# Router and experts in one block, the first tile's product ahead of the second tile's turn, the carried phase added by one VectorE instruction

## What was changed

The block of the router is dissolved into that of the experts: its instructions stand at the head of each engine's program, and what used to be ordered by the end of the block is ordered by the semaphores `known` and `first_hi`. On TensorE the first tile's product (`up(0, 0)`) comes ahead of the second tile's turn, and ScalarE and VectorE follow in that order. VectorE splits the first tile right after the low part of w1, and takes the low part of w2 after the second tile's split. In the attention one VectorE instruction multiplies and adds the carried phase, in place of two on GpSimd. The diff, cut to its core:

```diff
@@ -353,13 +353,6 @@
                     pool.tensor_tensor(tan[:], aim[:, f % 2], rinv[:], ALU.mult).then_inc(tan_done, 1)
                 if valid(2 * it - 5):
                     update(2 * it - 5)
-                if f is not None and f >= 2:
-                    pool.wait_ge(s_carry[f % 2], (f // 2) * 16)
-                    pool.tensor_scalar(carry[:, f % 2], carry[:, f % 2], -TURN, None, ALU.mult).then_inc(scaled, 1)
-                    pool.wait_ge(scaled, f)
-                    pool.wait_ge(phi_done, f + 1)
-                    row = phi[0:1].rearrange("p u c -> p (u c)")
-                    pool.tensor_tensor(row, row, carry[:, f % 2], ALU.add).then_inc(carried, 1)


         @block.vector
@@ -507,6 +500,11 @@
                     dve.tensor_tensor(kt[:, m % 2], kt[:, m % 2], Rinv[:], ALU.mult).then_inc(qk_done, 1)
                 if valid(a):
                     mask(a, 0)
+                if f is not None and f >= 2:
+                    dve.wait_ge(s_carry[f % 2], (f // 2) * 16)
+                    dve.wait_ge(phi_done, f + 1)
+                    row = phi[0:1].rearrange("p u c -> p (u c)")
+                    dve.scalar_tensor_tensor(row, carry[:, f % 2], -TURN, row, ALU.mult, ALU.add).then_inc(carried, 1)
                 if m is not None:
                     dve.wait_ge(cs_done, m + 1)
                     dve.wait_ge(qk_done, 2 * m + 2)
@@ route() is gone; its statements move into experts() @@
...
@@ experts(), gpsimd @@
+            for i in range(2):
+                pool.wait_ge(x_out[i], NTOK // P // 2 * 16)
+            pool.wait_ge(rows_known, 1)
+            for r in range(AHEAD):
+                pool.indirect_dma_start(out=xg[:, r], out_offset=None, in_=x_rows,
+                                        in_offset=bass.IndirectOffsetOnAxis(ap=slots.gather[:, r:r + 1], axis=0)
+                                        ).then_inc(s_g[r], 16)
+            pool.wait_ge(known, 2)
             tiles(pool, step)
             for p in range(2):
                 pool.wait_ge(s_s[p], 16 * ((NTILE - p + 1) // 2))
@@ experts(), tensor @@
+            pe.wait_ge(hot, 1)
...
+            ins.then_inc(mapped, 1)
+            pe.wait_ge(known, 1)
             turn_x(0, 0)
+            up(0, 0)
             turn_x(1, 1)
-            up(0, 0)
             tiles(pe, step)

         def half_of(t, n):
@@ experts(), scalar @@
+            act.wait_ge(s_w1[0], 16)
+            act.activation(w1s[HI][:, 0], wbuf1[:, 0], ACT.Copy).then_inc(first_hi, 1)
+            act.wait_ge(s_w2[0], 16)
+            act.activation(w2s[HI][:, 0], wbuf2[:, 0], ACT.Copy).then_inc(first_hi, 1)
             hi_of_x(0, 0)
+            relu(0)
             hi_of_x(1, 1)
-            relu(0)
+            act.wait_ge(known, 2)
             tiles(act, step)

@@ experts(), vector @@
...
+            dve.wait_ge(mapped, 1)
+            link(dve.tensor_scalar(sl[:], psM[:, 0:NG], float(P), io_q[:], ALU.mult, ALU.add))
+            dve.tensor_tensor(slots.gather[:], sl[:], psM[:, NG:2 * NG], ALU.add).then_inc(rows_known, 1)
+
+            link(dve.tensor_tensor(ge[:], wide(io_g[:], E), inner(end[:, 1:E + 1], NG), ALU.is_ge))
+            link(dve.tensor_reduce(te[:], ge[:], AX.X, ALU.add))
+            link(dve.tensor_scalar(te[:], te[:], float(E - 1), None, ALU.min))
+            dve.tensor_copy(slots.tile_expert[:], te[:]).then_inc(known, 1)
+            dve.wait_ge(first_hi, 1)
+            dve.tensor_tensor(w1s[LO][:, 0], wbuf1[:, 0], w1s[HI][:, 0], ALU.subtract).then_inc(w1_lo, 1)
+            lo_of_x(0, 0)
+            link(dve.tensor_tensor(sl[:], sl[:], psM[:, NG:2 * NG], ALU.add))
+            link(dve.tensor_scalar(is_pad[:], sl[:], float(NTOK), None, ALU.is_ge))
+            link(dve.tensor_tensor(is_pad[:], is_pad[:], io_gp[:], ALU.mult))
+            link(dve.tensor_tensor(slots.scatter[:], sl[:], is_pad[:], ALU.add))
+
+            dve.memset(sl[:, 0:1], 1.0)
+            link(dve.tensor_tensor(sl[:, 1:NG], te[:, 1:NG], te[:, 0:NG - 1], ALU.not_equal))
+            link(dve.tensor_scalar(is_pad[:], te[:], float(E - 1), None, ALU.is_lt))
+            link(dve.tensor_tensor(sl[:], sl[:], is_pad[:], ALU.mult))
+            dve.scalar_tensor_tensor(slots.tile_next[:], te[:], 1.0, sl[:], ALU.add, ALU.mult).then_inc(known, 1)
+            relu(0)
+            lo_of_x(1, 1)
+            dve.wait_ge(first_hi, 2)
             dve.tensor_tensor(w2s[LO][:, 0], wbuf2[:, 0], w2s[HI][:, 0], ALU.subtract).then_inc(w2_lo, 1)
-            lo_of_x(0, 0)
-            lo_of_x(1, 1)
-            relu(0)
+            dve.wait_ge(known, 2)
             tiles(dve, step)


@@ -1703,10 +1663,6 @@
                 w1_lo, w2_lo = sem("w1_lo_ready"), sem("w2_lo_ready")

                 staged, parts = (wbuf1, wbuf2, s_w1, s_w2), (w1s, w2s, w1_lo, w2_lo)
-                xg = split.enter_context(nc.sbuf_tensor("xg", [P, 4, DM], F32))
-                first = xg, [sem(f"gathered{r}") for r in range(4)]
-                route(nc, router, slots, staged, parts, x_rows, x_out, first)
-

                 stage = [wbuf1[:, h].rearrange("p k f -> p (k f)")[:, 0:KD * FF].rearrange("p (k f) -> p k f", k=KD)
                          for h in range(2)]
@@ -1719,7 +1675,7 @@
                         sp.wait_ge(split, n)
                         sp.dma_start(stage[j], w.rearrange("(k p) f -> p k f", p=P)).then_inc(s_c[j], 16)

-                experts(nc, x_rows, y_rows, w1, w2, staged, parts, ident, slots, router, first, ffn_weights)
+                experts(nc, x_rows, x_out, y_rows, w1, w2, staged, parts, ident, slots, router, ffn_weights)
         ffn(nc, y_rows, out, stage, s_c, ident, slots.gate)
```

More of the change, by code:

```diff
@@ L119, in gated_attention @@
         lm_done, ze_done, l_done = sem("log_magnitude_done"), sem("eps_over_magnitude_done"), sem("log_gate_done")
-        phi_done, scaled, carried = sem("phase_done"), sem("carry_scaled"), sem("carry_added")
+        phi_done, carried, filled = sem("phase_done"), sem("carry_added"), sem("consts_filled")
         th_made, l_made = sem("turns_made"), sem("log_decay_made")
@@ L329, in _ @@
             pool.memset(causal[:], 1.0)
-            pool.memset(causal_turn[:], 1.0 / TURN).then_inc(scaled, 1)
-            pool.wait_ge(scaled, 1)
+            pool.memset(causal_turn[:], 1.0 / TURN).then_inc(filled, 1)
+            pool.wait_ge(filled, 1)
             pool.affine_select(out=causal[:], in_=causal[:], compare_op=ALU.is_ge, fill=0.0, base=0,
@@ L797, in _, with load_expert, experts @@
                 ins.then_inc(logits_made, 1)
[L800 to L809, removed]
+def load_expert(eng, w1, w2, e, wbuf1, wbuf2, s_w1, s_w2):
+    eng.dma_start(wbuf1[:, e % 2], w1[e].rearrange("(k p) f -> p k f", p=P)).then_inc(s_w1[e % 2], 16)
+    eng.dma_start(wbuf2[:, e % 2], w2[e].rearrange("(c p) d -> p c d", p=P)).then_inc(s_w2[e % 2], 16)
+def experts(nc, x_rows, x_out, y_rows, w1, w2, staged, parts, ident, slots, router, then_load):
+    E, DM, F = w1.shape
+    KD, FC = DM // P, F // P
+    HB = F // BANK
+    NTILE = slots.tiles
+    CB = BANK // P
     wbuf1, wbuf2, s_w1, s_w2 = staged
     w1s, w2s, w1_lo, w2_lo = parts
-    xg, s_g = first
+    RING = 4
+    AHEAD = RING
+    NTOK = slots.tokens
+    NI, NG = router.ss.shape[1], slots.gather.shape[1]
+    SPAN = 6
     io_e, io_p, io_g, io_i, io_0, io_q, io_gp = (router.io_e, router.io_p, router.io_g, router.io_i, router.io_0,
@@ L821, in sem @@
             return ctx.enter_context(nc.semaphore(name))
-        t3, mx = sb("t3", [P, NI, E]), sb("mx", [P, NI])
+        t3, best = sb("t3", [P, NI, E]), sb("best", [P, NI])
         onehot, incl = sb("onehot", [P, E, NI], BF16), sb("incl", [P, E, NI], BF16)
@@ L831, in route @@
         ge, te = sb("ge", [P, NG, E]), sb("te", [P, NG])
[L833 to L929, removed]
-            dve.tensor_copy(slots.tile_expert[:], te[:])
-            dve.wait_ge(w1_hi, 1)
-            dve.tensor_tensor(w1s[LO][:, 0], wbuf1[:, 0], w1s[HI][:, 0], ALU.subtract).then_inc(w1_lo, 1)
-            link(dve.tensor_tensor(sl[:], sl[:], psM[:, NG:2 * NG], ALU.add))
-            link(dve.tensor_scalar(is_pad[:], sl[:], float(NTOK), None, ALU.is_ge))
-            link(dve.tensor_tensor(is_pad[:], is_pad[:], io_gp[:], ALU.mult))
-            link(dve.tensor_tensor(slots.scatter[:], sl[:], is_pad[:], ALU.add))
-            dve.memset(sl[:, 0:1], 1.0)
-            link(dve.tensor_tensor(sl[:, 1:NG], te[:, 1:NG], te[:, 0:NG - 1], ALU.not_equal))
-            link(dve.tensor_scalar(is_pad[:], te[:], float(E - 1), None, ALU.is_lt))
-            link(dve.tensor_tensor(sl[:], sl[:], is_pad[:], ALU.mult))
-            link(dve.scalar_tensor_tensor(slots.tile_next[:], te[:], 1.0, sl[:], ALU.add, ALU.mult))
-            dve.wait_ge(w2_hi, 1)
@@ L947, in load_expert @@
-def load_expert(eng, w1, w2, e, wbuf1, wbuf2, s_w1, s_w2):
-    eng.dma_start(wbuf1[:, e % 2], w1[e].rearrange("(k p) f -> p k f", p=P)).then_inc(s_w1[e % 2], 16)
```

(77 more changed lines are left out.)

## The computation

```python
# attention: B, H, S, D = 4, 8, 768, 48
for t in range(S):
    ar, ai = (a_re_n[:, :, t, :, None], a_im_n[:, :, t, :, None])
    new_re = ar * S_re - ai * S_im
    new_im = ar * S_im + ai * S_re
    kv = np.einsum('bhd,bhe->bhde', k[:, :, t], v[:, :, t])
    S_re, S_im = (new_re + kv, new_im)
    y[:, :, t] = np.einsum('bhd,bhde->bhe', q[:, :, t], S_re)
...
# experts: N, D, E, F = 3072, 384, 8, 1024
expert_idx = np.argmax(logits, axis=1)
...
for e in range(E):
    mask = expert_idx == e
    h = np.maximum(x[mask] @ w1[e], 0.0)
    out[mask] = gate_w[mask, None] * (h @ w2[e])
...
# dense layer: d_ff = 768
h = np.maximum(np.maximum(x @ w1, x @ w2), x @ w3)
return (h @ w_out)
```

## Where the time went without the edit

| | |
|---|---|
| median of 3 runs | 964.33 us (962.84 to 964.49) |
| the profiled execution's own time | 965.89 us |
| its span | 964.2 us |
| attention | 0 to 298 us, TensorE busy 236.46 us |
| router, to the first tile's turn | 298 to 323.5 us, TensorE busy 2.71 us |
| experts | 323.5 to 624 us, TensorE busy 294.76 us |
| dense layer | 624 to the end, TensorE busy 314.13 us |
| granted TensorE clock in the four | 0.93, 0.52, 0.98, 0.97 |

### Profiler output for the unedited kernel

How to read it: one execution, slowest core, us unless ns; L and a number is a source line. 1 busy time by engine, 2 the same in 40 slices (tenths; PEclk the granted TensorE clock), 3 DMA queues, 4 the chain that set the end, 5 groups by cost and what they waited for, 6 DMA issues and landing times. The chain is left out here.

```text
span 964.2 us, 15449 instructions
## 1 busy us (share of the span) xinstructions
PE 848.1 (88%) x5232; PEld 746.0 (77%) x5233; DVE 477.8 (50%) x745; ACT 372.8 (39%) x583; POOL 172.4 (18%) x202
## 2 busy tenths in 40 slices
PE   1587998999883499999999999939999999999996
PEld 0376877888782389999999999827888888888886
DVE  4667788777666465356445532325333232333321
ACT  5777767777743153324432321232211111111110
POOL 4223333344210312212122221100000000000000
PEclk9789899899997599999999999979999999999999
DMA  8545555556540443344153411020101010100000
GB/s 176 113 82 100 119 105 100 115 106 156 161 117 18 153 175 108 108 171 174 38 179 131 147 34 41 26 73 1 34 17 50 17 49 16 49 8 25 8 25 33
DMA packets 171874, 80.96 MB, mean 84 GB/s; under 512 B 146292, under 2 KB 164604, under 8 KB 171816
## 3 DMA queue, kind: packets, MB, share of 16 engines
q1 hardware_dynamic: 167848, 68.00, 26.8%
q0 software_dynamic: 3968, 12.19, 3.8%
HBM read 64.38 MB, written 15.77 MB: 83 GB/s over the span
## 5 line engine op out<-in xcount | busy, mean ns | idle before, releaser
L1541 PE MATMUL fbank<-yT,wc 128*128 128x512 f32 x972 | 227.1, 392 | 3.1 <-DVE wc L1625 1.5
L1541 PEld LDWEIGHTS fbank<-yT,wc 128*128 128x128 f32 x972 | 181.0, 188 | 41.2 <-DVE wc L1625 2.5
L1079 PE MATMUL ebank<-w_part,xT 128*128 x558 | 137.4, 400 | 0.6 <-issue 0.6
L1108 PE MATMUL ebank<-w_part,hidT 128*128 x744 | 135.0, 336 | 2.5 <-DVE hidT L1193 2.5
L1108 PEld LDWEIGHTS ebank<-w_part,hidT 128*128 128x128 f32 x744 | 130.4, 188 | 5.4 <-issue 3.1
L1079 PEld LDWEIGHTS ebank<-w_part,xT 128*128 128x128 f32 x558 | 104.1, 191 | 22.1 <-issue 1.2
L1150 ACT ACTIVATE hidT<-ebank 128x512 fp32r<-128x512 f32 x62 | 33.8, 596 | 156.3 <-PE ebank L1093 156.3
L1527 PE MATMUL fbank<-wo,hm 128*128 128x384 f32 x432 | 81.4, 342 | 4.4 <-DVE hm L1595 2.2
L1527 PEld LDWEIGHTS fbank<-wo,hm 128*128 128x128 f32 x432 | 77.4, 191 | 7.3 <-DVE ob L1618 3.1
L1570 ACT ACTIVATE top<-fbank 128x512 f32<-128x512 f32 x36 | 21.5, 598 | 147.8 <-PE fbank L1541 147.8
L553 PE MATMUL bank<-QT,KT 96*128 96x128 f32 x384 | 57.9, 297 | 22.3 <-DVE score L371 20.7
(11 more groups left out here) (208 smaller groups left out, 1304.9 us busy)
## 6 DMA issues: line engine op xcount, KB each, us to landing
wbuf<-in_moe_w_dram SPq DMA_DIRECT2D x16, 1536.0 KB, 8.0
are<-in_a_re_dram SPq DMA_DIRECT2D x24, 192.0 KB, 3.4
aim<-in_a_im_dram SPq DMA_DIRECT2D x24, 192.0 KB, 3.6
qt<-in_q_dram SPq DMA_DIRECT2D x24, 192.0 KB, 3.6
kt<-in_k_dram SPq DMA_DIRECT2D x24, 192.0 KB, 3.6
vt<-in_v_dram SPq DMA_DIRECT2D x24, 192.0 KB, 3.5
x_rows<-xo SPq DMA_DIRECT2D x24, 192.0 KB, 2.6
yt<-y_rows SPq DMA_DIRECT2D x6, 768.0 KB, 4.7
```

The source lines that it names most:

```text
L1079: ins = pe.matmul(psH[b][:], xT[x_part][:, p, k], w1s[w_part][:, bass.ds(half, 1), k, b * BANK:(b + 1) * BANK].rearrange("p a f -> p (a f) ...
L1108: ins = pe.matmul(psY, hidT[h_part][:, c], w2s[w_part][:, bass.ds(half, 1), c].rearrange("p a d -> p (a d)"), start=n + c == 0, stop=n == ...
L1541: ins = pe.matmul(psU[f % 2][j][:], wc[a][:, j, k, f * P:(f + 1) * P], yT[b][:, p, k], start=n + k == 0, stop=n == 2 and k == KD - 1)
```

## On the chip

Faster: a run takes 1.1% less time than it did.

The changed kernel takes 954.11 us (median of 4 runs, 952.84 to 955.09) against 964.41 us for the kernel before (4 runs, 962.84 to 965.84). The ratio is 0.9887, with a 95% interval of 0.987 to 0.9904, so 9.3 to 12.5 us are saved. The time lies inside the forecast range. The two profiled executions differ by more, 12.8 us in span, because each is a single draw.

The account below looks back on a forecast made before the run. Attention was taken as bound by alternating VectorE and ScalarE, router to experts by a waiting chain, and all that follows by TensorE. 964.3 us less 7.8 for the hand-over and zero for the carry gave 956.5, range 953.5 to 960.5.

Parts of the forecast that it names:

- The hand-over from router to experts: Between router and experts: without the barrier and in the new order, about 7.8 us saved.
- The first tile lies in SBUF long before it is used: At the hand-over: first gather lands between 317.3 and 319.1 us, yet TensorE turns the tile only at 323.60.
- The product could start 7.6 to 9.4 us earlier: At the experts' start: first product at 319.3 to 321.1 us instead of 328.68, 7.6 to 9.4 us earlier.
- the second tile's turn behind the product: In the experts: this turn and its two copies, about 1.9 us, follow the product; 0.5 to 1 us given back.
- The low part of w2 falls under the turns and the second tile's product: In the experts: VectorE's 3.36 us for w2's low part run under the second tile's product, which doesn't need it.
- The carried phase: In the attention rounds: moving the carry's add from GpSimd to VectorE was put at zero, within 1 us.
- GpSimd, freed of its product, saves nothing on the path: In the attention rounds: relieving GpSimd of its multiply on the carry gains zero on the critical path.
- fit the gap: In attention: the added VectorE instruction, taken at 0.96 us, fits VectorE's 1.65 us idle time before ScalarE's wave.
- The rival: In attention: added instruction misses the gap, costing 9.6 us over ten rounds, about 966 us; slower by over 0.2%: chance 0.06.

## Looking back

### Why the prediction was right in total, and where it missed

The forecast was 956.5 us, and 954.11 us was measured. The total was within range, but one of its terms was wrong.

**The hand-over from router to experts was forecast at 7.8 us, and it is the main cause.** With router and experts in one block in the new order, and the carry left on GpSimd, the kernel took 955.41 us against 965.0 before: 8.8 us saved (7.0 to 10.6) of the 10.9 us that the whole change saves by its ratio. The parts of the step came out as follows.

- The first tile lies in SBUF long before it is used. This held. In the changed kernel TensorE turns it 3.35 us after the gather's issue, where it had been 9.42 us (314.18 to 323.60).
- The product could start 7.6 to 9.4 us earlier. It starts 8.63 us earlier, counted from the router's first instruction.
- Two things had held it, and both mattered. With the barrier (the end of the block, where all engines meet) taken away alone the kernel saved 4.3 us; with the order changed alone 3.3 us; with both 8.8 us. Without the barrier but in the old order, the tile is turned at 317.04 us and then its low part waits until 321.98, because VectorE spends 3.35 us on w2 first.
- I charged 0.5 to 1 us for the second tile's turn behind the product. In the traces the lead shrinks only by 0.3 us, from 8.63 at the first product to 8.33 at the end of the experts, but four traces with the hand-over of before differ there by 1.1, so the charge itself was not measured. The low part of w2 falls under the turns and the second tile's product, as forecast.

**The carried phase was forecast at nothing, and that step failed.** The sentence that failed is that GpSimd, freed of its product, saves nothing on the path. With the carried phase moved alone the kernel took 962.12 us against 965.0, 2.0 us saved (0.7 to 3.3). The added VectorE instruction took 0.94 us and did fit the gap, as forecast. What I overlooked is what GpSimd's multiply does to VectorE. The timeline of the eighth of the attention's rounds in the kernel before:

```profile
155.69 0.83 POOL L343 TENSOR_TENSOR state<-fresh,decay 96x384 f32<-96x384 f32 x1 [3.60 <-PE bank L574]
...
156.60 2.12 POOL L358 TENSOR_SCALAR carry<-carry 1x768 f32<-1x768 f32 x1
156.67 1.56 DVE L497 SCALAR_TENSOR_TENSOR logr<-lnr,rinv 128x768 f32<-128x768 f32 x1 [0.27 <-ACT rinv L293]
...
160.49 0.68 DVE L371 TENSOR_TENSOR score<-bank,causal 128x512 f32<-128x512 f32 x1
161.31 1.13 PE L553 MATMUL bank<-QT,KT 96*128 96x128 f32 x8 [2.50 <-DVE score L371]
...
163.60 1.06 PE L537 MATMUL bank<-ident,Qcs 128*96 128x128 f32 x4
...
169.69 0.55 DVE L465 TENSOR_SCALAR are<-are 128x768 f32<-128x768 f32 x1
```

And the same round in the changed kernel:

```profile
154.61 0.83 POOL L343 TENSOR_TENSOR state<-fresh,decay 96x384 f32<-96x384 f32 x1 [3.95 <-PE bank L572]
...
155.24 1.01 DVE L490 SCALAR_TENSOR_TENSOR logr<-lnr,rinv 128x768 f32<-128x768 f32 x1 [0.27 <-ACT rinv L293]
...
158.51 0.68 DVE L364 TENSOR_TENSOR score<-bank,causal 128x512 f32<-128x512 f32 x1
159.11 0.94 DVE L507 SCALAR_TENSOR_TENSOR phi<-carry,phi 1x768 f32<-1x768 f32 x1
159.34 1.13 PE L551 MATMUL bank<-QT,KT 96*128 96x128 f32 x8 [1.97 <-DVE score L364]
...
161.91 1.06 PE L535 MATMUL bank<-ident,Qcs 128*96 128x128 f32 x4
...
167.95 0.55 DVE L458 TENSOR_SCALAR are<-are 128x768 f32<-128x768 f32 x1
```

Before, GpSimd starts the multiply right behind its state update, 0.07 us ahead of VectorE's subtraction into logr, and the subtraction takes 1.56 us; now it takes 1.01. VectorE's mask (the line into score) then comes 3.27 us after the subtraction's start instead of 3.82, and TensorE waits 1.97 us for it instead of 2.50. In both kernels TensorE's four transposes after that wait take 1.06 us, against 0.60 before it: the granted clock is 0.50 there (163.60 to 164.70 us before, 161.90 to 163.00 after), the lower level of 1.2 GHz. Measured from the subtraction's start, the next round begins after 12.71 us instead of 13.02: 0.31 us saved in this round. In the rounds around it where the transposes stay at 0.60 us, both kernels need 21.47 to 21.49 us, with a subtraction of 1.55 us or of 0.96, so there the shorter subtraction gains nothing.

That the multiply costs the time was tested. With VectorE adding the carry and GpSimd still multiplying a spare row, the kernel took 965.99 us; with GpSimd's old add on spare rows in place of that multiply it took 963.94. Both carry 1.5 us of a late start that the edit itself made. Less these, nothing is left of the saving in the first, and all of it in the second.

How the multiply costs it is seen in part. A stretched subtraction is not always its work. In the kernel before, the subtraction took 1.54 to 1.56 us in six rounds; in four of them GpSimd's state update (0.83 us) stood 0.09 to 0.10 us ahead of it, and the changed kernel, which has no multiply, has two such rounds as well. The multiply matters where the state update has ended before the subtraction starts, as in the eighth round above. Without it the subtraction then takes 0.96 us, as in the seventh round of the changed kernel:

```profile
132.75 0.83 POOL L343 TENSOR_TENSOR state<-fresh,decay 96x384 f32<-96x384 f32 x1 [3.59 <-PE bank L572]
...
133.74 0.96 DVE L490 SCALAR_TENSOR_TENSOR logr<-lnr,rinv 128x768 f32<-128x768 f32 x1 [0.27 <-ACT rinv L293]
```

In the five traces with a multiply, seven rounds up to the eleventh are of this kind, and each lasted 21.80 or 21.81 us. In the three traces without one, five are, and each lasted 21.47 to 21.49. The round behind such a round with the multiply has the state update just ahead of its subtraction in all six cases up to the eleventh, and lasted 21.79 us in four of them and 23.46 or 23.47 in two. Where the multiply met the subtraction in the twelfth round (three traces, the kernel before among them), the rest of the attention took 63.05 to 63.07 us; in four of the other five it took 62.25 or 62.26. For the kernel before this makes an estimate of 0.3 us for the eighth round, 0.3 for the ninth (by 21.79 against 21.48) and 0.8 for the last rounds, 1.4 of the 2.0. It compares rounds of single traces, so that the stretched subtraction is the way in which the multiply costs them fits the traces but was not tested by itself.

The rest stays open, and so does the cause of the slowest rounds. They lasted 23.68 and 23.47 us before and 23.06 after, but over all eight traces they do not go with the multiply: one or two of 22.65 us and more in four of the five traces with it and none in the fifth, and one in each of the three without it. They differ from one execution of the same code to the next.

The Trainium skill, page "SBUF — State Buffer", section "Who interferes with whom", says that a VectorE instruction with two SBUF inputs contends with a GpSimd instruction that reads SBUF. The traces agree: the subtraction reads lnr and rinv, both in SBUF, and takes 0.96 us alone and 1.55 beside GpSimd's work. The Trainium skill, same page, section "Summary: rules for kernel authors", says that the second of the two to issue is fully blocked until the first has finished. The eighth round above does not show that: beside a multiply of 2.12 us that began first, the subtraction lost 0.6 us and ended before it. GpSimd's idle add comes close to it: when VectorE's instruction on the carried phase began, the add still had 1.15 us to run, and the instruction took 1.97 us instead of 0.94. GpSimd's spans in the profile are rough, though.

**The rival** that I named, the added instruction costing its full 0.96 us in ten rounds, did not come about: it took 0.94 us, and even at 1.96 us and more, beside GpSimd's idle add, the kernel lost nothing that can be seen.

### What to carry to other kernels

Where a barrier stands between two stages, look at when the data of the first item behind it has landed, and then at what each engine does ahead of that item. Taking the barrier away gave 4.3 us here, and moving one 3.35 us VectorE instruction and a turn behind the first product gave another 4.5 in the same place. And an engine that is off the critical path can still lengthen another's instructions: before calling its work free, compare the durations of its neighbours in rounds where it runs beside them and rounds where it doesn't. Then look at where the lengthened instruction stands: about 1 us more in VectorE's gap cost nothing here, while 0.6 us more ahead of the mask, for which TensorE waits, went with rounds up to 0.3 us longer.

### What the runs showed of the hardware

- VectorE's subtraction over 128x768 with two SBUF inputs takes 0.96 us alone, 1.01 to 1.30 where a GpSimd instruction that began 0.3 us or more ahead still overlaps its start, and 1.54 to 1.56 where one started 0.06 to 0.11 us ahead of it. That one can be the state update (96x384, 0.83 us) or a multiply on a single partition (1x768, 2.12 us).
- The order of starts seems to decide who pays. In the round of the kernel before that is shown above, GpSimd's add began 0.07 us behind VectorE's product into kt (159.62 us, 0.94 us long) and left that at its usual length, while the add took 2.55 us against 1.81 in another round. Where GpSimd's idle add began 0.86 us ahead of VectorE's instruction on the carried phase, that instruction took 1.97 us instead of 0.94.
- The same attention code ended at 298.05, 298.94, 299.49 and 299.72 us in four profiled executions, a spread of 1.7 us. A term of 2 us can't be read from one pair of traces in this kernel; here it took 12 runs against 24.
- A memset of one partition (1x2304) held GpSimd for 2.01 us, where one of 128x128 took 0.20 and one of 128x384 took 0.42: the time went with the elements in a partition, and not with the number of partitions.
